# Attention and two feed-forward layers on one core: the first chunk's relu, square and split one unit later, and its turns one step later

## The edit

Stage three's relu, square, high part and low part are issued one unit later in the order of ScalarE and VectorE. In all stages with interleaved attention the turns of probabilities (transposes) stand one step later on TensorE, and with them their copies. For the last tile alone, the mean of squares and what follows it (epsilon, power, spread, scaling) stand two steps later.

```diff
-    I_AT, N_AT, WINDOW_AT, T_AT = (3, 5), (3, 3, 5, 5), 8, (5, 5, 7, 7)
+    I_AT, N_AT, WINDOW_AT, T_AT = (3, 5), (3, 3, 5, 5), 8, (6, 6, 8, 8)
     PV_AT, SQ_AT, XG_AT, RED_AT = (10, 0), (10, 0), (11, 4), (11, 1)
-    ONES_AT, EPS_AT, POW_AT, SPREAD_AT, XN_AT = (12, 5), (12, 5), (12, 5), (14, 7), (15, 8)
+    ONES_AT, EPS_AT, POW_AT, SPREAD_AT, XN_AT = (14, 5), (14, 5), (14, 5), (16, 7), (17, 8)
@@ ScalarE, stage three
             for u in range(F2):
                 attention_steps(WIDE_AT + 2 * u)
-                relu(u)
+                if u > 0:
+                    relu(u - 1)
                 attention_steps(WIDE_AT + 2 * u + 1)
-                if u > 0:
-                    g_high(u - 1)
+                if u > 1:
+                    g_high(u - 2)
+            relu(F2 - 1)
+            g_high(F2 - 2)
             g_high(F2 - 1)
@@ VectorE, stage three
                 attention_steps(WIDE_AT + 2 * u)
                 if u % 2 == 0:
                     w_low(SLOT3 + u // 2 + AHEAD)
-                scaled_square(u)
+                if u > 0:
+                    scaled_square(u - 1)
                 attention_steps(WIDE_AT + 2 * u + 1)
-                if u > 0:
-                    g_low(u - 1)
+                if u > 1:
+                    g_low(u - 2)
+            scaled_square(F2 - 1)
+            g_low(F2 - 2)
             g_low(F2 - 1)
```

## The program it belongs to

```python
def reference(q, k, v, moe..., moe2...):      # B 2, H 8, S 768, D 64; 1536 tokens of 512
    # attention: own window of |i - j| < 16, and 24 block keys (max of 32 keys, mean of 32 values)
    scores_all = concat([where(mask_l, scale * q @ k.T, -1e9), scale * q @ k_sum.T + log(32)])
    a = exp(scores_all - max); a = a / (sum(a) + 1e-9)
    x = a @ concat([v, v_sum])
    # layers one and two: 512 -> 1536 -> 512
    xn = x / sqrt(mean(x * x) + 1e-6) * rms_g
    g, val = xn @ w_gate, xn @ w_val
    x2 = (g * sigmoid(g) * val) @ w_out
    # layers three and four: 512 -> 2048 -> 512
    r = maximum(x2 @ w_in, 0)
    return (s * (r * r) + b) @ w_out2
```

## Baseline

| | |
|---|---|
| median of 3 executions | 650.62 us (650.02 to 653.58) |
| the profiled execution | 653.58 us, its span 651.8 us |
| TensorE matmul busy | 624.5 us, 96% of the span |
| TensorE weight load busy | 505.0 us, 77% |
| VectorE busy | 408.3 us, 63% |
| ScalarE busy | 298.1 us, 46% |
| GpSimd busy | 109.3 us, 17% |
| mean granted TensorE clock | 0.987 of full speed |

### Its profile

How to read it: one execution, slowest core, us unless ns; L and a number is a source line. 1 busy time by engine, 2 the same in 40 slices (tenths; PEclk the granted TensorE clock), 3 DMA queues, 4 the chain that set the end, 5 groups by cost and what they waited for, 6 DMA issues and landing times.

```text
span 651.8 us, 9128 instructions
## 1 busy us (share of the span) xinstructions
PE 624.5 (96%) x3225; PEld 505.0 (77%) x3225; DVE 408.3 (63%) x758; ACT 298.1 (46%) x618; POOL 109.3 (17%) x180
## 2 busy tenths in 40 slices
PE   9999999999797977999999999999999999899998
PEld 5799878788575856888888888888878887788886
DVE  7997776554346654946787787773268877643211
ACT  5864543422426443215445445733147777732211
POOL 6735315245234141200000000000000000000000
PEclk9999999899989997999999999999999999999999
DMA  9851632233212121113211113210200113110003
GB/s 316 282 175 50 219 98 78 64 107 137 85 63 72 65 65 40 58 39 123 65 46 52 66 41 120 64 33 0 98 2 32 65 62 132 42 56 1 0 1 129
DMA packets 25292, 52.88 MB, mean 81 GB/s; under 512 B 7584, under 2 KB 11808, under 8 KB 25248
## 3 DMA queue, kind: packets, MB, share of 16 engines
q1 hardware_dynamic: 24096, 50.21, 23.3%
q10 hardware_dynamic: 1152, 2.10, 0.9%
HBM read 49.16 MB, written 3.15 MB: 80 GB/s over the span
## 4 chain that ended last, share of the span: by engine, by line
PE 75%; issue 14%; POOL 6%; ACT 2%; DVE 1%; DMA 1%; SPq 0%; POOLq 0%; ACTq 0%
PE mlp L583 10%; PE mlp L584 10%; PE mlp L585 10%; PE scores L584 4%; PE scores L583 4%; PE scores L585 4%; POOL probs L2047 2%; POOL w_hi L2071 2%; PE mlp L820 2%; PE mlp L819 2%; PE mlp L821 2%; PE attn_out L583 1%; PE attn_out L585 1%; PE attn_out L584 1%; PE turns L536 1%
## 5 line engine op out<-in xcount | busy, mean ns | idle before, releaser
L583 PE MATMUL mlp<-x_hi,w_hi 128*128 128x512 f32 (+1 forms) x192 | 71.8, 374 | 0.0
L1472 DVE TENSOR_TENSOR w_lo<-w_raw,w_hi 128x1024 fp32r<-128x1024 f32 x36 | 49.0, 1362 | 32.3 <-POOL w_hi L2071 32.3
L584 PE MATMUL mlp<-x_lo,w_hi 128*128 128x512 f32 (+1 forms) x192 | 69.2, 361 | 0.0
L585 PE MATMUL mlp<-x_hi,w_lo 128*128 128x512 f32 (+1 forms) x192 | 69.2, 360 | 0.0
L2047 POOL TENSOR_SCALAR probs<-probs,row_inv 128x184 f32<-128x184 f32 x88 | 40.4, 476 | 120.9 <-DVE row_inv L1512 120.9
L583 PE MATMUL mlp<-parts,w_hi 128*128 128x512 f32 x132 | 52.3, 396 | 0.0
L585 PE MATMUL mlp<-parts,w_lo 128*128 128x512 f32 x132 | 52.1, 395 | 0.0
L2071 POOL TENSOR_SCALAR w_hi<-w_raw 128x1024 fp32r<-128x1024 f32 x36 | 47.4, 1320 | 24.8 <-PE attn_out L706 16.8
L1753 DVE TENSOR_TENSOR hid_rounded<-hid,x_rows_rounded 128x1024 fp32r<-128x1024 f32 x16 | 19.4, 1224 | 45.1 <-ACT x_rows_rounded L1261 45.1
L1023 ACT ACTIVATE probs<-probs,neg_max 128x184 f32<-128x184 f32 x88 | 38.5, 442 | 10.4 <-DVE neg_max L1499 9.9
L1128 ACT ACTIVATE w_hi<-w_raw 128x1280 fp32r<-128x1280 f32 x20 | 25.3, 1266 | 37.3 <-PE attn_out L706 21.1
(11 more groups left out here) (318 smaller groups left out, 1596.6 us busy)
## 6 DMA issues: line engine op xcount, KB each, us to landing
w_raw<-in_w_up SPq DMA_DIRECT2D x40, 512.0 KB, 3.6
w_raw<-in_w_down SPq DMA_DIRECT2D x16, 512.0 KB, 3.6
w_raw<-in_w_down SPq DMA_DIRECT2D x8, 384.0 KB, 3.0
w_raw<-in_w_down_pairs SPq DMA_DIRECT2D x6, 512.0 KB, 3.6
qT<-in_q_t SPq DMA_DIRECT2D x11, 256.0 KB, 4.8
kT<-in_k_t SPq DMA_DIRECT2D x4, 464.0 KB, 4.8
kT<-in_k_t SPq DMA_DIRECT2D x4, 400.0 KB, 5.3
v_all<-in_v_win SPq DMA_DIRECT2D x6, 256.0 KB, 7.1
```

Of the source, the lines that this page charges most:

```text
L583: pe.matmul(acc, wh, hi, start=first, stop=False, skip_group_check=onto)
L584: pe.matmul(acc, wh, lo, start=False, stop=False, skip_group_check=onto)
L585: return pe.matmul(acc, wl, hi, start=False, stop=final, skip_group_check=onto)
L1472: dve.tensor_tensor(lo_at(n), raw_at(n), hi_at(n).bitcast(F32), ALU.subtract).then_inc(w_lo_ready, 1)
```

## Timing with the edit

The edit saved 0.88% of the run time.

The changed kernel takes 645.68 us (median of 5 executions, 644.39 to 647.03), the kernel before 651.23 us (5 executions, the three of the page before and two more). The ratio is 0.9912, with a 95% interval of 0.9885 to 0.9939: faster by 5.6 us, clear of the noise. It is under 2%, though, and so counts as "same" in the forecast's chances, which gave that 0.04. The forecast was 631 us; the kernel is 14.7 us above it.

What follows compares the result with a forecast made beforehand. TensorE sets the pace, standing still only where interleaved attention work comes late. From 650.6 us, 17.7 us of waits and 2.0 us of clock come off, giving 630.9 us; predicted 631 us, range 627.5 to 637.5.

Steps and rivals of the forecast that it cites:

- the forecast's chances: For the whole kernel's time: 0.94 faster, 0.04 same, 0.02 slower.
- the late relu, square and split: ScalarE and VectorE, one unit later: relu finds its matmuls done, so scores reach probabilities without waiting for TensorE's progress.
- 1.40 us of matmuls ahead of each turn: TensorE: turns one step later put six more matmuls ahead of them, 1.40 us against a first wait of 2.01 us.
- all but about 1 us of their 15.9: TensorE's waits for normalised probabilities ahead of the turns, 15.9 us (12.6 and 3.3), keep only about 1 us.
- 0.8 us of its 3.6 us: TensorE's wait ahead of the last mean of squares: two steps, 2.8 us of matmuls, against 3.6 us; 0.8 us remains.
- 2.0 us from the clock: TensorE's half clock behind the two longest waits costs about 3.1 us, of which only 2 us is counted as gain.
- two stretches, worth 3.1 us: TensorE behind the two longest waits: 2.16 us busy at 0.51 and 4.00 us at 0.50 of the clock.
- 17.7 us: Forecast fall of TensorE's waits, 19.5 us in all, ahead of the turns and the last mean of squares.
- The rival named in the forecast: TensorE's unit u waits for unit u - 3's bank; 13 waits cost 18.2 us, about 651 or 653 us; thought unlikely.
- The strongest way to the other side: The bank rival: relus a unit later make TensorE wait, 18.2 us cancelling the gain; thought unlikely.

## Review

### Why the forecast of 631 us was wrong

The main cause of the outcome: TensorE's waits on probabilities (15.9 us between 60 and 340 us) went, but a wait of 13.6 us for GpSimd came in their place. TensorE spreads `rstd`, which is 1 over the root of a token's mean square, over the partitions with one small instruction. In the kernel before this spread stood behind the second pair of turns; the change moved the turns one step on and left the spread where it was, ahead of them, though `rstd` is made after the probabilities that the turns need. With the spread and the scaling of x that follows it moved one step on too, behind the turns again, the kernel took 631.5 us instead of 645.7 us, at a ratio to the kernel before of 0.9688 (0.9674 to 0.9703).

Point by point:

- The forecast took the late relu, square and split to decouple a tile's scores from TensorE's progress. That was right. Made alone, that part gave 6.6 us (645.1 against 651.8 us), and brought the inverse of the first pair's sums from 11.2 to 9.0 us after the scores.
- It put 1.40 us of matmuls ahead of each turn and expected the turns to lose "all but about 1 us of their 15.9". This is the step that failed. The sum counted only waits present in the old trace and did not follow what else waits on the same chain. TensorE ran its instructions in the order of the program: the spread, which never waited while it stood behind the turns' wait, waited up to 3.8 us once the turns were moved past it. The later turns alone made the kernel 9.3 us slower (661.1 us). With the turns put back in the changed kernel it took 638.4 us, some 7 us less than with them. With the spread moved along, the later turns gain about 7 us instead (631.5 against 638.4 us).
- The estimate of 1 us for what the turns keep was too low as well. In the changed kernel they waited for nothing, but only because TensorE had already stood at the spread; with the spread behind them, 4.0 us of waits on probabilities were left.
- Why `rstd` is later than the probabilities: GpSimd's power, which makes `rstd` (0.54 us), stands behind the second pair's four multiplications (2.52 us), and VectorE adds the epsilon, which the power needs, only 14.9 us after the scores. With the epsilon moved ahead of VectorE's inverse and the power ahead of GpSimd's multiplications, the change kept all its offsets and took 631.3 us; its two waits of 3.84 us fell to 1.1 us. Of the 2.7 us, about 2.4 us is the order on GpSimd and 0.3 us that on VectorE; the 1.1 us left is VectorE coming late to the epsilon. What makes it late was not found: moving the weights' low part out of its way, two steps later, brought the second inverse only 0.3 us forward (14.6 to 14.2 us after the scores), and the kernel took 648.1 us.
- The last mean of squares, forecast to keep 0.8 us of its 3.6 us, kept 0.7 us. Made alone, that part gave 5.2 us, since about 2.5 us of half clock went with it.
- The forecast counted 2.0 us from the clock. About as much came in the changed kernel: by mean clock and span of the two profiled executions the missing clock fell from 8.5 to 5.8 us. But the term was too small for what it meant to count. It was read from two stretches, worth 3.1 us, while the whole of the kernel before missed up to 8.5 us; and in the changed kernel the new waits brought slow stretches of their own, granted 0.63, 0.79 and 0.72 of the clock, some 4.8 us by the same measure. With the spread behind the turns the mean was 1.00.
- That the kernel with the spread moved, 631.5 us, lands on the forecast is in part luck. Its profile has waits of 4.7 us for 19.5, a fall of 14.8 us where the forecast had 17.7 us, and gains up to 8.5 us of clock where it had 2.0 us. (The two sum to 23.3 us; the two profiled spans, 651.8 and 629.1 us, are 22.7 us apart, the medians 20.2 us.)
- The rival named in the forecast, TensorE waiting for a bank whose relu comes a unit later, did not happen: no such wait is in the changed kernel's profile.

The strongest way to the other side was looked for in the moved work. It lay in what stayed.

### What to carry to other kernels

When an instruction is moved later on an engine that works in order, list everything that stood behind it and now stands ahead, and ask for each when its own input is ready, not whether it waited in the old profile. Move dependents that share a chain together, or give the small urgent one (here a power of one element per partition) its place ahead of the long work in its queue. After each such move look for the next holder of the wait. Here it was the turns, then the spread, then the bank that the next scores write: with the second pair's turns and the spread yet another step later the kernel stayed at 631.6 us, and only with the scaling of x, which reads that bank, moved one step forward again did it reach 628.3 us.

### What the runs showed of the hardware

GpSimd's four multiplications of 128x184 elements took 1.60 us while VectorE stood still, 2.52 us beside part of its work, and 3.86 us beside an unbroken run of VectorE operations with two SBUF operands. With those cut to one column they took 1.60 us again, and 3.85 us one tile later in the same program, where they were whole. Removing a wait of VectorE can therefore slow GpSimd. Moving VectorE's low part of the weights out of its wait of 2.75 us, to a place beside the second pair's multiplications, stretched these from 2.5 to 3.9 us, and the kernels took 1.8 us (on the changed kernel; the intervals overlap) and 3.1 us (with the spread moved) longer by their ratios. Not all of that is GpSimd's: the same move put another low part ahead of the first inverse, which came 1.1 us later. The Trainium skill, page "GPSIMD Engine Reference", section "Key points", says that GpSimd shares its SBUF interfaces with VectorE and contends with instructions that have two SBUF inputs. These traces agree, though they don't separate the number of inputs from VectorE's work as such.

TensorE was granted half its clock (0.50, the 1.2 GHz level of 2.4 GHz) for some microseconds around the end of each wait of 3.3 us or more (up to 5.5 us) that was looked at, and had a mean of 1.00 in the four fastest kernels, whose waits were 1.7 us at most. Between these the length of one wait doesn't settle it. In the changed kernel a wait of 2.79 us near 131 us was followed by full clock and one of 2.76 us near 177 us by 0.52; with the turns put back in the changed kernel a wait of 2.17 us near 200 us was followed by full clock and one of 2.19 us near 225 us by 0.50. In the kernel before, one stretch was granted 0.86 and 0.71 behind waits of 1.32 and 0.27 us, while none fell after waits of 2.01 and 0.27 us; and with the same two waits of 1.32 and 0.27 us near 125 us, the kernel in which the last mean of squares alone was moved was granted 1.00 there. Shortening one wait from 3.6 to 0.9 us gave 5.2 us, where the half clock behind it went too. Stretches of the kernel before, with the granted clock ahead of the DMA share:

```profile
124.00:128.00 4.00, 2.41 (x13) 1.90 (x13) 1.21 (x5) 2.46 (x9) 2.62 (x5) 0.86 0.00 0
128.00:132.00 4.00, 4.00 (x18) 3.31 (x17) 0.76 (x5) 0.39 (x2) 3.33 (x7) 0.71 0.31 98
200.00:204.00 4.00, 1.72 (x12) 1.06 (x10) 1.72 (x9) 3.87 (x15) 2.15 (x5) 1.00 0.00 0
204.00:208.00 4.00, 3.16 (x16) 2.26 (x14) 3.04 (x7) 1.77 (x5) 1.03 (x3) 1.00 0.30 68
```

The first two are those behind the wait of 1.32 us, the last two those with and behind the waits of 2.01 and 0.27 us. The Trainium skill, page "TensorE: Matmul & The Clock Gate", section "What's actually happening", has the clock gated to one of these two levels by TensorE's own recent activity. The traces agree.
